# Probabilities stationary in quarters of 32 columns, values moving: one output row per query

**Profile.** How to read it: one execution, slowest core, us unless ns; L and a number is a source line. 1 busy time by engine, 2 the same in 40 slices (tenths; PEclk the granted TensorE clock), 3 DMA queues, 4 the chain that set the end, 5 groups by cost and what they waited for, 6 DMA issues and landing times.

```text
span 908.0 us, 12397 instructions
## 1 busy us (share of the span) xinstructions
PE 886.9 (98%) x4467; PEld 726.4 (80%) x4467; DVE 524.9 (58%) x970; ACT 431.0 (47%) x708; POOL 141.9 (16%) x147
## 2 busy tenths in 40 slices
PE   6999999999999999999999998999999999999996
PEld 4677777777777888878887887988888888888885
DVE  6787887877865544436543656734345443445363
ACT  4667867777677322344233423433434243424360
POOL 2021211221222000000500060510000000005063
PEclk9999999999999999999999999999999999999998
DMA  5133341331642433322532253546252544426464
GB/s 126 36 85 93 99 119 51 117 108 45 191 149 94 138 105 108 112 93 94 198 127 92 93 185 134 186 134 211 91 182 90 186 146 156 167 99 247 160 226 170
DMA packets 84305, 119.03 MB, mean 131 GB/s; under 512 B 19258, under 2 KB 47930, under 8 KB 84256
## 3 DMA queue, kind: packets, MB, share of 16 engines
q1 hardware_dynamic: 79328, 104.08, 35.6%
q0 software_dynamic: 4928, 14.35, 4.5%
HBM read 89.12 MB, written 29.39 MB: 131 GB/s over the span
## 4 chain that ended last, share of the span: by engine, by line
PE 95%; DVE 3%; ACT 1%; issue 1%; POOL 0%; DMA 0%; POOLq 0%; DVEq 0%; SPq 0%; ACTq 0%
PE psum L846 13%; PE psum L930 11%; PE psum L931 11%; PE psum L932 11%; PE psum L946 10%; PE psum L947 10%; PE psum L945 10%; PE psum L811 4%; PE psum L831 4%; PE psum L832 4%; PE psum L788 2%; PE psum L943 2%; PE psum L942 2%; PE psum L1127 1%; PE psum L800 1%; DVE neg_max L1505 1%
## 5 line engine op out<-in xcount | busy, mean ns | idle before, releaser
L846 PE MATMUL psum<-probs,vx 128*128 128x386 f32 x384 | 155.6, 487 | 0.1
L945 PE MATMUL psum<-down_hi,hid_hi 128*128 128x512 f32 x384 | 150.9, 393 | 0.0
L946 PE MATMUL psum<-down_lo,hid_hi 128*128 128x512 f32 x384 | 149.9, 390 | 0.0
L947 PE MATMUL psum<-down_hi,hid_lo 128*128 128x512 f32 x384 | 149.9, 390 | 0.0
L1194 ACT ACTIVATE probs<-psum 128x384 f32<-128x384 f32 x192 | 90.3, 489 | 62.8 <-PE psum L832 60.6
L1378 ACT ACTIVATE hid_hi<-psum 128x448 fp32r<-128x448 f32 x64 | 34.8, 543 | 173.5 <-PE psum L932 173.5
L1505 DVE TENSOR_REDUCE neg_max<-psum 128x1 f32<-128x768 f32 x96 | 91.3, 955 | 26.4 <-PE psum L811 22.6
L1874 DVE SCALAR_TENSOR_TENSOR hid_lo<-psum,hid_hi 128x384 fp32r<-128x384 f32 x64 | 35.6, 557 | 110.5 <-ACT hid_hi L1378 110.5
L1540 DVE TENSOR_TENSOR up_lo<-raw,up_hi 128x1024 fp32r<-128x1024 f32 x56 | 68.5, 1224 | 53.3 <-ACT down_hi L1229 53.2
L831 PE MATMUL psum<-qa,ka 102*128 102x384 f32 x192 | 93.5, 487 | 0.8 <-DVEq L1518 0.7
L931 PE MATMUL psum<-sx_lo,up_hi 128*128 128x448 f32 x256 | 93.6, 366 | 0.0
(11 more groups left out here) (230 smaller groups left out, 1538.9 us busy)
## 6 DMA issues: line engine op xcount, KB each, us to landing
raw<-in_moe_w SPq DMA_DIRECT2D x64, 512.0 KB, 4.3
raw<-in_moe_w_in SPq DMA_DIRECT2D x24, 512.0 KB, 3.4
raw<-in_moe_w_out SPq DMA_DIRECT2D x24, 512.0 KB, 5.1
slot_x<-zeros SPq DMA_DIRECT2D x7, 1024.0 KB, 5.6
slot_rows<-slot_x SPq DMA_DIRECT2D x8, 768.0 KB, 6.6
raw_q<-in_q SPq DMA_DIRECT2D x30, 192.0 KB, 3.3
raw_k<-in_k SPq DMA_DIRECT2D x30, 192.0 KB, 3.7
slot_y<-y_sb SPq DMA_DIRECT2D x7, 768.0 KB, 3.6
```

The lines of the kernel that those rows point to most:

```text
L846: mm(psum[:, 5 + half, 0:WIDE], vx[:, n % 2, c], probs[:, at % SLOTS], start=(c == 0), stop=(c == J - 1)).then_inc(unit_done, 1)
L945: mm(dst, hid_hi[:, held, cols], down_hi[:, slot, f % GP], start=(f == 0), stop=False)
L946: mm(dst, hid_hi[:, held, cols], down_lo[:, slot, f % GP], start=False, stop=False)
L947: return mm(dst, hid_lo[:, held, cols], down_hi[:, slot, f % GP], start=False, stop=(f == pieces - 1))
```

**Old kernel.**

| | us |
|---|---|
| median of 3 runs | 911.89 (910.85 to 913.51) |
| time of the profiled execution | 909.75 |
| its span in the profile | 908.0 |
| PE busy | 886.9 (98%) |
| DVE busy | 524.9 (58%) |
| ACT busy | 431.0 (47%) |
| POOL busy | 141.9 (16%) |

**Reference program.**

```python
scores = scale * np.matmul(q, k.transpose(0, 1, 3, 2))
scores = np.where(mask, scores, -1000000000.0)
scores = scores - np.max(scores, axis=-1, keepdims=True)
attn = np.exp(scores)
attn = attn / (np.sum(attn, axis=-1, keepdims=True) + 1e-09)
return np.matmul(attn, v).astype(np.float32)
...
x = np.ascontiguousarray(attn_out.transpose(0, 2, 1, 3)).reshape(B * S, H * D)
x = _moe_ref(x=x, **moe_kwargs)
return _moe2_ref(x=x, **moe2_kwargs)
```

**Patch.** The operands of the values' product change places. The probabilities are stationary, 32 columns (queries) at a time, and write to one quarter of the partitions each; the values (64 columns and 2 of ones) move. Each matmul of 128x128 against 386 columns becomes 12 of 128x32 against 66 columns, still f32. All six chunks of keys are gathered before a half's product is computed, so nine units of probabilities are held instead of three. The result has one row per query with its sum beside it, for which DVE has a plain reciprocal of six elements a partition; POOL multiplies; the two heads of a pair are then turned back by six transposes on PE, which ACT and DVE split into the high and low parts. The mean of the values, which DVE read from the two extra columns, comes from a sum by POOL and four more matmuls a head. The maxima's rows are written by POOL after a small copy by DVE.

```diff
-    WIDE = S // 2 + 2
+    WIDE = D + 2
+    X_COLS = J * WIDE
+    MAX_AT = 512 - P
+    X_BANK = 6
+    HELD = J + J // 2
...
+            def max_to_rows(m):
+
+                pool.wait_ge(v_summed if m else consts_pool, m or 8)
+                pool.wait_ge(max_copied, m + 1)
+                for half in range(2):
+                    if half:
+                        pool.wait_ge(max_rows, 2 * m + 1)
+                    tiles = slice(half * J // 2, (half + 1) * J // 2)
+                    full = (J, J // 2, P)
+                    nc.gpsimd.tensor_tensor(
+                        qa[TOP:ROWS, m % SLOTS, half * HALF:(half + 1) * HALF].rearrange("r (j q) -> r j q", q=P),
+                        max_low[:].rearrange("r (o q) -> r o q", o=1).broadcast_to(full),
+                        own_tile[0:J, tiles].rearrange("r (j o) -> r j o", o=1).broadcast_to(full), ALU.mult)\
+                        .then_inc(max_rows, 1)
+
+            def sum_values(n):
+
+                pool.wait_ge(v_in[n % 2], DMA * (n // 2 + 1))
+                if n:
+                    pool.wait_ge(v_summed, n)
+                else:
+                    pool.wait_ge(max_rows, 2)
+                chain.link(nc.gpsimd.tensor_tensor(v_three[:], vx[:, n % 2, 0:J // 2], vx[:, n % 2, J // 2:J], ALU.add))
+                chain.link(nc.gpsimd.tensor_tensor(v_two[:], v_three[:, 0], v_three[:, 1], ALU.add))
+                if n >= 2:
+                    pool.wait_ge(half_done, 2 * (n - 1))
+                nc.gpsimd.tensor_tensor(v_all[:, n % 2], v_two[:], v_three[:, 2], ALU.add).then_inc(v_summed, 1)
+
+            def divide(n):
+
+                pool.wait_ge(sum_ready, n + 1)
+                pool.wait_ge(max_rows, 2 * min(n + 2, HEADS))
+                if n % 2 == 0 and n:
+                    pool.wait_ge(x_turned, n)
+                nc.gpsimd.tensor_tensor(x_nat[:, :, own(n)], x_sum[:, :, 0:D], x_inv[:].broadcast_to((P, J, D)),
+                                        ALU.mult).then_inc(head_out, 1)
+
+            max_to_rows(0)
             for n in range(HEADS):
                 if n:
-                    refine(n - 1, 1)
-                    if n % 2 == 0:
-                        pair_lo(n - 1, 0)
-                refine(n, 0)
-                if n and n % 2 == 0:
-                    pair_lo(n - 1, 1)
-            refine(HEADS - 1, 1)
-            pair_lo(HEADS - 1, 0)
-            pair_lo(HEADS - 1, 1)
+                    divide(n - 1)
+                sum_values(n)
+                if n + 1 < HEADS:
+                    max_to_rows(n + 1)
+            divide(HEADS - 1)
...
-            def values(n, u):
-
-                half, c = divmod(u, J)
-                at = UNITS * n + u
-                if n == 0 and u == 0:
-                    pe.wait_ge(consts_pool, 8)
-                if u == 0:
+            def values(n, half):
+
+                held = value_bank(n)
+                if half == 0:
+                    if n == 0:
+                        pe.wait_ge(consts_pool, 8)
                     pe.wait_ge(v_in[n % 2], DMA * (n // 2 + 1))
-                if c == 0 and n:
-                    pe.wait_ge(head_out, 2 * (n - 1) + half + 1)
-                pe.wait_ge(probs_ready, at + 1)
-                mm(psum[:, 5 + half, 0:WIDE], vx[:, n % 2, c], probs[:, at % SLOTS], start=(c == 0),
-                   stop=(c == J - 1)).then_inc(unit_done, 1)
-
-            def ahead(n, u):
-
-                if u + 2 < UNITS:
-                    turned(n, u + 2)
-                elif n + 1 < HEADS:
-                    turned(n + 1, u + 2 - UNITS, n + 2 if u + 2 == UNITS else None)
+                    if n >= 2:
+                        pe.wait_ge(sum_ready, n - 1)
+                    if held == X_BANK and n >= 2:
+                        pe.wait_ge(pair_lo_ready, n - 1)
+                for j in range(J // 2):
+                    to = half * J // 2 + j
+                    for c in range(J):
+                        if j == 0:
+                            pe.wait_ge(probs_ready, UNITS * n + half * J + c + 1)
+                        for first in range(0, P, QUAD):
+                            last = mm(psum[first:first + QUAD, held, to * WIDE:(to + 1) * WIDE],
+                                      probs[:, (UNITS * n + half * J + c) % HELD, j * P + first:j * P + first + QUAD], vx[:, n % 2, c],
+                                      start=(c == 0), stop=(c == J - 1))
+                if half:
+                    pe.wait_ge(v_summed, n + 1)
+                    for first in range(0, P, QUAD):
+                        last = mm(psum[first:first + QUAD, held, X_COLS:X_COLS + WIDE], ones_v[:], v_all[:, n % 2],
+                                  start=True, stop=True)
+                last.then_inc(half_done, 1)
+
+            def turn_x(g, part):
+
+                pe.wait_ge(head_out, 2 * g + 2)
+                if part:
+                    pe.wait_ge(pair_lo_ready, 2 * g + 1)
+                for j in range(J // 2):
+                    last = nc.tensor.transpose(psum[:, X_BANK, j * P:(j + 1) * P], x_nat[:, part * J // 2 + j], ident[:])
+                last.then_inc(x_turned, 1)
...
+                near, far = n + 1 < HEADS, n + 2 < HEADS
+                turned(n, 3)
+                if near:
+                    scores(n + 1, 3)
+                turned(n, 4)
+                turned(n, 5)
+                if far:
+                    similarity(n + 2)
+                turned(n, 6)
+                if near:
+                    scores(n + 1, 4)
+                turned(n, 7)
+                turned(n, 8)
+                if near:
+                    scores(n + 1, 5)
+                if n and n % 2 == 0:
+                    turn_x(n // 2 - 1, 0)
+                values(n, 0)
+                if far:
+                    turn_onehot(n + 2)
+                if near:
+                    turn_max(n + 1)
+                turned(n, 9)
+                if n and n % 2 == 0:
+                    turn_x(n // 2 - 1, 1)
+                turned(n, 10)
+                turned(n, 11)
+                if far:
+                    scores(n + 2, 0)
+                if near:
+                    turned(n + 1, 0)
+                    turned(n + 1, 1)
+                if far:
+                    scores(n + 2, 1)
+                if near:
+                    turned(n + 1, 2)
+                if far:
+                    scores(n + 2, 2)
+                values(n, 1)
...
-                if at >= SLOTS:
-                    act.wait_ge(unit_done, at - SLOTS + 1)
-                copy(probs[:, at % SLOTS, 0:HALF], psum[:, 2 + at % SLOTS, 0:HALF], ACT.Exp, scale=float(D) ** -0.5)\
+                if at >= HELD:
+                    act.wait_ge(half_done, (at - HELD) // J + 1)
+                copy(probs[:, at % HELD], psum[:, 2 + at % SLOTS, 0:HALF], ACT.Exp, scale=float(D) ** -0.5)\
                     .then_inc(probs_ready, 1)
 
-            def reciprocals(n, half):
-
-                act.wait_ge(unit_done, UNITS * n + (half + 1) * J)
-                if n:
-                    act.wait_ge(head_out, 2 * (n - 1) + half + 1)
-                if n or half:
-                    act.wait_ge(recip_ready, 2 * n + half)
-                copy(less_sum[own(n)], psum[other(n), 5 + half, 0:HALF], ACT.Copy, scale=-1.0, bias=-1e-9)\
-                    .then_inc(sum_ready, 1)
-                act.wait_ge(sum_ready, 2 * n + half + 1)
-                copy(log_sum[own(n)], less_sum[own(n)], ACT.Ln, scale=-1.0).then_inc(log_ready, 1)
-                act.wait_ge(log_ready, 2 * n + half + 1)
-                copy(near[own(n)], log_sum[own(n)], ACT.Exp, scale=-1.0).then_inc(near_ready, 1)
-
-            def pair_hi(n, half):
-
-                act.wait_ge(head_out, 2 * n + half + 1)
-                copy(xt_hi[:].rearrange("p c n -> p (c n)")[:, x_columns(n, half)], head_x[:, half], ACT.Copy)\
+            def pair_hi(g, part):
+
+                act.wait_ge(x_turned, 2 * g + part + 1)
+                copy(xt_hi[:].rearrange("p c n -> p (c n)")[:, x_columns(g, part)], psum[:, X_BANK, 0:HALF], ACT.Copy)\
...
-            def max_to_rows(m, use, first, count):
-
-                full = (J, count, P)
-                dve.wait_ge(prep_ready, prep[use] + 1)
-                dv.scalar_tensor_tensor(
-                    out=qa[TOP:ROWS, m % SLOTS, first * P:(first + count) * P].rearrange("r (j q) -> r j q", q=P),
-                    in0=psum[0:J, 7, 0:P].rearrange("r (o q) -> r o q", o=1).broadcast_to(full), scalar=LARGEST,
-                    in1=own_tile[0:J, first:first + count].rearrange("r (j o) -> r j o", o=1).broadcast_to(full),
-                    op0=ALU.min, op1=ALU.mult).then_inc(prep_free, 1)
-                dve.wait_ge(prep_free, prep[use] + 1)
-                dve.sem_inc(max_rows, 1)
-
-            def head_result(n, half):
-
-                rows, held = own(n), psum[own(n), 5 + half]
-                if n >= 2:
```

(197 more changed lines are left out.)

15 lines of the change are left out of this document (2 added, 13 removed).

**Outcome.** The edit cost 1.8% of the run time.

The changed kernel takes 928.09 us (median of 4 runs, 924.59 to 930.24) against 911.37 us for the kernel before on the same chip: a ratio of 1.0178, with a 95% interval of 1.0159 to 1.0197. It is slower by 16.7 us.

What follows compares the result with a forecast made beforehand. The prediction took PE to bound attention. To 912 us it added 9 for the values' product, 7 for turning back and 4 for the mean: 932 us, between 865 and 985, with a 0.57 chance of slower by over 0.3%.

Steps and rivals of the forecast that it cites:

- PE bounds attention, so only its time counts: Attention: PE is 95% of the chain that ended last, so shorter work on ACT and DVE buys nothing by itself.
- The price of the product: Values' product in attention: neighbouring quarters overlap, 0.057 us per small product, 0.69 us per unit, 9 us more in all.
- the strongest way to the other side: Values' product: all four quarters run side by side, 0.33 us per unit, saving 60 us, ending at 863 us.
- The extras: Added PE work in attention: 48 transposes for turning back, 7 us, and the mean's 64 small matmuls, about 4 us.
- Waits may be offset: Attention: waits on the maxima's rows through DVE and POOL may be offset by vanishing waits on single exponentials; no size given.

**Why the time came out as predicted, and why the sum behind it was wrong.**

The main cause of the 16.7 us: the new product is 55 us cheaper, but the order around it takes back more than that, above all because PE waits for row maxima (29.5 us of its weight loads' time, 6.3 before) and stands still for 14 us until more of its instructions have landed. The forecast of 932 us, slower, was met within 4 us, but by two errors that cancelled.

- **PE bounds attention, so only its time counts.** Right for the kernel before: cutting the maxima's reductions there by 0.4 us each gave only 3 us. It failed as a guide to the changed kernel, where the same cut, half of the scores left out of each maximum, gave 17 us (928.1 to 911.3). Once PE's work per head shrinks, a chain through DVE becomes the bound.
- **The price of the product.** I took 0.69 us per unit, with neighbouring quarters overlapping in pairs, and so 9 us more in all. Measured are 0.355 us per unit and 55 us less. All four quarters run side by side nearly as well as in the case that I named as the strongest way to the other side (0.33 us). With the loops exchanged so that six matmuls in a row went to one quarter, a block took 5.95 us instead of 2.13 and the kernel 1045.6 us. This was the step that failed: the price of the overlap was a guess, with no row behind it.
- **The extras.** Turning back was put at 7 us and the mean at 4. The transposes took 7.2 us for 42 of the 48 by the groups of lines, and the mean's loads 0.19 us a head, 3 us. Right.
- **"Waits may be offset."** This was the second error, of nearly the opposite size. The order put 144 records in one piece and the scores close together elsewhere: a maximum takes 0.96 us and the next scores need it, so only one fits beside a block of 2.1 us. With the scores, and the one-hot transposes, placed between thirds of each block the wait for maxima fell from 29.5 to 1.5 us and the kernel took 906.2 us, 22 us less than the changed kernel and 0.6% less than the one before. Putting the maxima's rows back on DVE made it 934.0 us; moving them to POOL was worth 6 us.
- **The stalls.** The sum had no term for them. They are 14 us in the changed kernel, and PE's waits of the one before have none. PE stood still for its instructions: every one of the 55 stalls of over 0.6 us, in eight kernels, ended 1.2 to 1.6 us after a packet of 16 KB had landed on the instruction queue. They depend on how fast PE gets through its instructions. With nearly a third of a block's time gone and all instructions kept, they grew to 21 us; with the loops exchanged, the same instructions at a slower pace, there were none; with bf16 operands, which halve the instructions of the product, there were none either, and the kernel took 880.9 us. Stores of zeros make them longer: with seven of these stores moved behind attention, two stalls of 3.2 and 2.4 us shrank to 1.2 and 0.7, a third of 3.5 us, in front of which a store of 2 MB had stayed, fell only to 3.1, and the time, 931.6 us, did not fall, since the dense layers took 4 us longer.

An account of the 17.0 us by which attention ended later, by the distance between two heads. PE's own work per head fell by 2.8 us (7.7 for the old products, less 4.3 for two blocks and 0.6 for the extras). Yet the heads without stalls follow at 16.0 to 16.3 us, where the kernel before has 16.4. So 2.5 us of waits and of entries into the quartered form came back in each of the 16 heads, some 40 us against the 45 saved, above all for maxima: with the scores spread through the blocks such a head takes 15.1 to 15.4 us. That leaves 22 us, from 5 us less to 17 more. The stalls are 14 of them, and the clock has a part in the other 8. The second transpose of maxima comes at 42.4 us, where it was 40.4, with a granted clock of 0.50 (the lower of the two levels, 1.2 and 2.4 GHz) from 14.3 to 31.4 and from 34.8 to 41.6 us. The changed kernel was at 0.50 again in two stretches of 3.4 us, one of them from 79.2 us, right behind the longest stall but one; the two heads that hold these stretches took 1.0 and 1.7 us more than 16.1. The kernel before ran at the lower level only up to about 19 us. What is left, some 3 us, is not assigned. The price of an entry is open too: loads pause for 0.25 us, but a kernel with 61 such pauses took 908.5 us and one with 76 took 906.2, as new waits for ACT came in.

**What to carry to other kernels.**

When a matmul's output has few columns, making the wide operand stationary in quarters, with consecutive matmuls on different quarters, can nearly halve its time even in f32; check the order of the loops first, since the wrong one costs a factor of 2.8. Then plan the gain as a new schedule: list what each producer on another engine needs between two of its inputs, and cut the faster block so that these pieces fall between. Count the instructions too, since PE, with a record every 15 ns in its blocks, had to wait for them here, and look for the idle time that a page files under "issue".

**What the runs showed of the hardware.**

- Records of 32 stationary and 66 moving f32 columns, in turn over four quarters, came every 14.8 ns (144 in 2.13 us); in bf16 every 9.0 ns (72 in 0.65 us). The Trainium skill, TensorE: Matmul & The Clock Gate, section "Wait — 56ns, not 53.3ns?", gives about 25 ns as the least distance between two starts; across quarters these runs show less.
- In series in one quarter the f32 record took 41 ns, less than the 55 ns that its share of columns of a 386-column record gives. Why is open.
- PE went on 1.2 to 1.6 us after a packet of instructions had landed, in all of its 55 stalls of over 0.6 us that show no other wait. Between 30 and 280 us the changed kernel's instruction queue moved 39 packets in 0.64 MB, the kernel before's 10 in 0.16 MB: 16 KB each. The Trainium skill, Advanced Engine Details and Errata, section ISA Cache, gives lines of 16 KB for 256 instructions, and the count agrees: 34 packets more in the whole program for 8,664 instructions more.
- One-hot transposes, which are 32 columns wide as well, followed a block of quartered products with no pause. In the kernel before, where they followed products of the full width, the loads paused for 0.5 us ahead of them, 6.8 us in 13 times.
- A stall of 3.15 us, from 75.6 to 78.8 us, was followed by 3.4 us at a granted clock of 0.50, from 79.2 us on; one of 3.53 us at 282.2 us was not.
